# Attention beside a split-precision MLP on one core: probabilities turned by VectorE in 32x32 blocks instead of by TensorE, with the attention's slots moved

### What is the reference?

```python
s = SCALE * (q_c @ k_full.T); s -= s.max(-1)
a = exp(s); a /= a.sum(-1) + 1e-9
x = a @ v_full                        # 3072 x 512 over the heads
h = x @ w_in;  y = max(0.01*h, h) @ w_out           # MLP 1, d_ff 2048
h = y @ w2_in; out = g(h) @ w2_out                  # MLP 2, g a rational function
```

### Which lines change?

Tile 1's three groups (done in tile 0's slots) and tile 0's (prologue) keep TensorE's transposes and the old slots under the names EARLY_..., `scores_first`, `values_first`. For the 18 groups of tiles 2 to 7:

- Slots: group 0 of a tile has its scores in slot 15, two tiles ahead of its use in MLP 1, and its values in slot 4 of the next; group 1 scores in 5, values in 9; group 2 scores in 10, values in 14. x_hi and x_lo are written in slots 5, 10 and 14.
- VectorE no longer subtracts the maxima; it makes `-SCALE*max` (a 128x8 operation), and ScalarE runs eight activations of 64 columns that subtract, exponentiate and sum the rows (`loop_exp`, as `first_exp` did in the prologue), in place of one of 512 columns.
- One slot after the scores VectorE adds the epsilon, inverts, multiplies the probabilities in SBUF by the inverses, and turns half of them: four block transposes, each of 32 partitions x 256 elements. One slot later it turns the other half, four more. The TensorE transposes, ScalarE's copy of `probs_t` and VectorE's `sum_rows` and `normalise` are gone.
- `values` reads `probs_t` in the new layout: its row half is the head set `st`, which alternates with each matmul, and both of the pair write the same 32 PSUM partitions in two banks. `turn_values` transposes the values straight out of PSUM.
- `scores` goes through the heads so that two matmuls in a row use the same row half (before, the row half alternated with the head within each set); `half_of` changes this for all 24 groups.
- The next group's scores wait for `turned` (the values turned out of PSUM) and not for x_lo; tile 1's `save_probs_t` waits for x_lo instead, on ScalarE.
- The host lays out q, k and v accordingly. The loads, their order and what they wait for stay.

```diff
-SCORES_AT = {3: 0, 7: 1, 11: 2}
-TRANSPOSE_AT = {f + 1: g for f, g in SCORES_AT.items()}
-VALUES_AT = {f + 2: g for f, g in SCORES_AT.items()}
-SAVE_AT = {f + 3: g for f, g in SCORES_AT.items()}
+EARLY_SCORES = {3: 0, 7: 1, 11: 2}
+EARLY_TRANSPOSE = {f + 1: g for f, g in EARLY_SCORES.items()}
+EARLY_VALUES = {f + 2: g for f, g in EARLY_SCORES.items()}
+EARLY_SAVE = {f + 3: g for f, g in EARLY_SCORES.items()}
+EARLY = 2 * GPT
+AHEAD = 15
+SCORES_AT = {AHEAD: 0, 5: 1, 10: 2}
+TURN_AT = {f + 1: g for f, g in SCORES_AT.items()}
+TURN_REST_AT = {f + 2: g for f, g in SCORES_AT.items()}
+VALUES_AT = {4: 0, 9: 1, 14: 2}
+SAVE_AT = {5: 0, 10: 1, 14: 2}
...
     def half_of(st, j):
-        return (j + st) % 2
+        return (st + j // 2) % 2
     def q_of(b, st, j, c):
-        at = (2 * st + j // 2) * P + c * CHUNK
+        at = (2 * st + j % 2) * P + c * CHUNK
         r0 = DH * half_of(st, j)
         return grp[b][r0:r0 + DH, at:at + CHUNK]
...
+    def v_of(b, st, j, c):
+        at = Q_W + K_W + (c * SLOTS + j) * DH
+        return grp[b][DH * st:DH * (st + 1), at:at + DH]
+    def attention(t, f, at):
+        if f not in at:
+            return None
+        to = t + 2 if f >= AHEAD else t + 1
+        if t == 0 and to == 1 or to >= TILES:
+            return None
+        return GPT * to + at[f], to, at[f]
+    def early(t, f, at):
+        return GPT + at[f] if t == 0 and f in at else None
             def wait_scores(g, c, own_place=False):
                 pe.wait_ge(qk_loaded[ring(c)], loads(g, c, (Q_W + K_W) // 512))
                 if not own_place:
-                    pe.wait_ge(x_ready, g)
+                    pe.wait_ge(turned, g)
             def scores(c, at):
+                for cc in range(CPG):
+                    for u in range(2):
+                        for q in range(SLOTS):
+                            st, j = q // 2, 2 * u + q % 2
+                            last = nc.tensor.matmul(
+                                psum[CHUNK * q:CHUNK * (q + 1), at.bank + u, KEYS * cc:KEYS * (cc + 1)],
+                                q_of(ring(c), st, j, cc), k_of(ring(c), st, j, cc), start=True, stop=True)
+                last.then_inc(scores_ready, 1)
...
-            def wait_values(g, c):
+            def wait_values(g, c, own_place=False):
                 pe.wait_ge(v_loaded[ring(c)], loads(g, c, V_W // 512))
-                pe.wait_ge(probs_t_ready, g + 1)
+                if g < EARLY:
+                    pe.wait_ge(probs_t_ready, g + 1)
+                else:
+                    pe.wait_ge(probs_turned, g - EARLY + 1)
             def values(c, at):
+                for cc in range(CPG):
+                    for j in range(SLOTS):
+                        for st in range(SETS):
+                            q0 = (j % 2) * 2 * P + (j // 2 * CPG + cc) * CHUNK
+                            last = nc.tensor.matmul(
+                                at.loop_values_at[CHUNK * j:CHUNK * (j + 1), st, :, cc, :],
+                                at.probs_t[DH * st:DH * (st + 1), q0:q0 + CHUNK],
+                                v_of(ring(c), st, j, cc), start=True, stop=True)
+                last.then_inc(heads_ready, 1)
...
+                    first, turn = early(t, f, EARLY_SCORES), early(t, f, EARLY_VALUES)
+                    ahead, due = attention(t, f, SCORES_AT), attention(t, f, VALUES_AT)
...
+                        for g in (first, ahead and ahead[0]):
+                            if g is not None:
+                                wait_scores(g, g)
+                        for g in (turn, due and due[0]):
+                            if g is not None:
+                                wait_values(g, g)
+                    gemm1(n0 + f, f % NF, (tp + f // NF) % 2, last_tile and f >= NF, wait_for_next)
+                    if first is not None:
+                        scores_first(first, loop_att[first % GPT])
...
+                    if ahead:
+                        scores(ahead[0], loop_att[ahead[2]])
+                    if due:
+                        values(due[0], loop_att[due[2]])
                     gemm2_a(n0 + f - LAG, f - LAG, t)
...
+            def loop_exp(g, at):
+                act.wait_ge(shifted, g + 1)
+                for u in range(2):
+                    for c in range(CPG):
+                        n = CPG * u + c
+                        last = nc.scalar.activation(at.loop_probs[:, n, :], at.scores[:, u, c, :], ACT.Exp,
+                                                    scale=SCALE, bias=at.safe[:, n:n + 1],
+                                                    accum_out=at.loop_sums[:, n:n + 1])
+                last.then_inc(exp_ready, 1)
             def save_probs_t(g, at):
                 act.wait_ge(transposed, g + 1)
+                if g >= GPT:
+                    act.wait_ge(x_ready, g)
                 nc.scalar.copy(at.probs_t, psum[:, at.bank, :]).then_inc(probs_t_ready, 1)
...
+            def loop_maxima(g, gi, tp, t, at):
+                dve.wait_ge(scores_ready, g + 1)
+                edge = None
+                if tp == 0 and gi == 0:
+                    edge = at.scores[:, :, 0, N_MEM:N_MEM + LEFT]
+                if tp == 1 and gi == GPT - 1:
+                    edge = at.scores[:, :, CPG - 1, KEYS - RIGHT:KEYS]
+                if edge is not None:
+                    nc.vector.tensor_scalar(edge, edge, NEG, None, ALU.add).then_inc(masked, 1)
+                    dve.wait_ge(masked, t + 1)
+                first_maxima(g, at)
+            def turn_blocks(at, quarters):
+                for q in quarters:
+                    for h in range(2):
+                        to = CHUNK * (q // 2 * 2 + h)
+                        last = nc.vector.transpose(
+                            at.probs_t[to:to + CHUNK, (q % 2) * 2 * P:(q % 2 + 1) * 2 * P].rearrange("p (n k) -> p n k", k=CHUNK),
+                            at.loop_halves[CHUNK * q:CHUNK * (q + 1), :, h, :])
+                return last
+            def turn_probs(g, at):
+                dve.wait_ge(exp_ready, g + 1)
+                nc.vector.tensor_scalar(at.safe, at.loop_sums, SUM_EPS, None, ALU.add).then_inc(sums_ready, 2)
+                dve.wait_ge(sums_ready, 3 * g + 2)
+                nc.vector.reciprocal(at.loop_inv, at.safe).then_inc(sums_ready, 1)
+                dve.wait_ge(sums_ready, 3 * g + 3)
+                nc.vector.tensor_tensor(at.loop_probs, at.loop_probs,
+                                        at.loop_inv.unsqueeze(2).broadcast_to([P, SETS * CPG, KEYS]),
+                                        ALU.mult).then_inc(normalised, 1)
+                dve.wait_ge(normalised, g + 1)
+                turn_blocks(at, (0, 1))
+            def turn_probs_rest(at):
+                turn_blocks(at, (2, 3)).then_inc(probs_turned, 1)
+            def turn_values(g, at):
+                dve.wait_ge(heads_ready, g + 1)
+                nc.vector.transpose(at.probs_t.rearrange("p (s n) -> p s n", s=SETS), at.loop_values).then_inc(turned, 1)
+            def save_low(g, gi, b, at):
+                dve.wait_ge(xh_ready, g + 1)
+                cols = slice(P * gi, P * (gi + 1))
+                nc.vector.tensor_tensor(x_lo[:, b, :, cols], at.loop_heads, x_hi[:, b, :, cols].bitcast(F32),
+                                        ALU.subtract).then_inc(x_ready, 1)
...
+                    if attention(t, f, VALUES_AT):
+                        g, to, gi = attention(t, f, VALUES_AT)
+                        turn_values(g, loop_att[gi])
+                    if attention(t, f, SAVE_AT):
+                        g, to, gi = attention(t, f, SAVE_AT)
+                        save_low(g, gi, to % 2, loop_att[gi])
+                    if attention(t, f, SCORES_AT):
+                        g, to, gi = attention(t, f, SCORES_AT)
+                        loop_maxima(g, gi, to % 2, to, loop_att[gi])
+                    if attention(t, f, TURN_AT):
+                        g, to, gi = attention(t, f, TURN_AT)
+                        turn_probs(g, loop_att[gi])
+                    if attention(t, f, TURN_REST_AT):
+                        g, to, gi = attention(t, f, TURN_REST_AT)
+                        turn_probs_rest(loop_att[gi])
```

More of the change, by code:

```diff
@@ L486, in values @@
                                     at.probs_t[DH * c2:DH * (c2 + 1), q0:q0 + CHUNK],
[L487 removed]
+                                    first_v_of(ring(c), st, j, cp, c2), start=True, stop=True)
                 last.then_inc(heads_ready, 1)
@@ L560, in tile_a @@
                             pe.wait_ge(x_ready, GPT * t + 2 * GPT)
-                    g0, c0 = GPT * t + GPT, GPT * (tp + 1)
+                    first, turn = early(t, f, EARLY_SCORES), early(t, f, EARLY_VALUES)
+                    ahead, due = attention(t, f, SCORES_AT), attention(t, f, VALUES_AT)
                     def wait_for_next():
[L564 to L577, removed]
+                        for g in (first, ahead and ahead[0]):
```

(37 more changed lines are left out.)

65 lines of the change are left out of this document (38 added, 27 removed).

### Where does the old version spend its time?

How to read it: one execution, slowest core, us unless ns; L and a number is a source line. 1 busy time by engine, 2 the same in 40 slices (tenths; PEclk the granted TensorE clock), 3 DMA queues, 4 the chain that set the end, 5 groups by cost and what they waited for, 6 DMA issues and landing times.

```text
span 1151.1 us, 22841 instructions
## 1 busy us (share of the span) xinstructions
PE 1136.9 (99%) x8950; PEld 1066.0 (93%) x8950; DVE 741.6 (64%) x1385; ACT 565.9 (49%) x1184; POOL 132.6 (12%) x132
## 2 busy tenths in 40 slices
PE   7999999999999999999999999999999999999998
PEld 6999999999999999999999999999999999999996
DVE  5554444444445454443327888888888888888886
ACT  4223223323233332322227676676767667676765
POOL 4991120211202112100000000000000000000000
PEclk8999999999999999999999999999999999999999
DMA  7662434334434255210786010020201002020000
GB/s 265 198 201 102 169 108 156 130 114 157 163 131 154 74 184 175 83 56 2 285 278 241 1 65 18 1 83 1 83 1 71 13 1 83 1 83 1 28 1 28
DMA packets 44311, 114.77 MB, mean 100 GB/s; under 512 B 5040, under 2 KB 5168, under 8 KB 44208
## 3 DMA queue, kind: packets, MB, share of 16 engines
q1 hardware_dynamic: 44208, 113.33, 28.5%
HBM read 77.66 MB, written 35.65 MB: 98 GB/s over the span
## 4 chain that ended last, share of the span: by engine, by line
PE 95%; DVE 2%; ACT 1%; issue 1%; DMA 0%; SPq 0%; DVEq 0%
PE psum L512 15%; PE psum L514 15%; PE psum L513 15%; PE psum L527 8%; PE psum L546 8%; PE psum L547 8%; PE psum L545 8%; PE psum L528 7%; PE psum L529 7%; PE psum L484 2%; PE psum L461 1%; PE psum L469 1%; DVE g_lo L860 1%; DVE scratch L857 0%; ACT g_hi L688 0%
## 5 line engine op out<-in xcount | busy, mean ns | idle before, releaser
L512 PE MATMUL psum<-x_hi,w_hi 128*128 128x384 f32 x1020 | 342.5, 336 | 1.5 <-DVE x_lo L851 1.5
L514 PE MATMUL psum<-x_hi,w_lo 128*128 128x384 f32 x1020 | 342.6, 336 | 0.0
L513 PE MATMUL psum<-x_lo,w_hi 128*128 128x384 f32 x1020 | 341.6, 335 | 0.0
L857 DVE TENSOR_TENSOR scratch<-psum,scratch 128x384 f32<-128x384 f32 x128 | 71.3, 557 | 237.6 <-ACT scratch L682 236.9
L682 ACT ACTIVATE scratch<-psum 128x384 f32<-128x384 f32 x128 | 62.8, 491 | 279.2 <-PE psum L514 275.3
L512 PEld LDWEIGHTS psum<-x_hi,w_hi 128*128 128x128 f32 x1020 | 191.5, 188 | 8.4 <-issue 2.3
L513 PEld LDWEIGHTS psum<-x_lo,w_hi 128*128 128x128 f32 x1020 | 191.5, 188 | 5.4
L514 PEld LDWEIGHTS psum<-x_hi,w_lo 128*128 128x128 f32 x1020 | 191.4, 188 | 0.0
L527 PE MATMUL psum<-g_hi,w_hi 128*128 128x384 f32 x512 | 177.5, 347 | 0.0
L529 PE MATMUL psum<-g_hi,w_lo 128*128 128x384 f32 x512 | 171.3, 335 | 0.0
L528 PE MATMUL psum<-g_lo,w_hi 128*128 128x384 f32 x512 | 171.2, 334 | 0.0
(11 more groups left out here) (75 smaller groups left out, 1407.4 us busy)
## 6 DMA issues: line engine op xcount, KB each, us to landing
raw<-weights_in SPq DMA_DIRECT2D x64, 256.0 KB, 4.1
scratch<-groups_in SPq DMA_DIRECT2D x21, 768.0 KB, 6.1
scratch<-groups_in SPq DMA_DIRECT2D x21, 512.0 KB, 4.4
w_hi_scratch<-w_high SPq DMA_DIRECT2D x32, 256.0 KB, 4.1
w_lo_scratch<-raw SPq DMA_DIRECT2D x32, 256.0 KB, 4.5
w_hi<-w_hi_scratch SPq DMA_DIRECT2D x32, 256.0 KB, 3.6
w_lo<-w_lo_scratch SPq DMA_DIRECT2D x32, 256.0 KB, 4.5
x_hi_scratch<-x_hi SPq DMA_DIRECT2D x8, 768.0 KB, 3.3
```

Source lines behind the costliest of these rows:

```text
L512: nc.tensor.matmul(bank, hi, x_hi[:, b, k, :], start=(k == 0), stop=False)
L513: nc.tensor.matmul(bank, hi, x_lo[:, b, k, :], start=False, stop=False)
L514: last = nc.tensor.matmul(bank, lo, x_hi[:, b, k, :], start=False, stop=(k == KT - 1))
```

### What were the times without the change?

| | |
|---|---|
| median of 3 runs | 1152.62 us |
| the profiled execution's own time | 1152.93 us |
| its span, first to last instruction | 1151.1 us |
| mean granted TensorE clock | 0.997 |
| TensorE busy | 1136.9 us (99%) |
| VectorE / ScalarE / GpSimd busy | 741.6 / 565.9 / 132.6 us |

### What was predicted before the run?

TensorE, busy 99% of the span, bounds the kernel. Transposes -8.3, stalls -2.9 and GpSimd's stretching +0.8 give -10.4 us from the profiled 1152.93: 1142.5, or 1142.2 as median, range 1140.0 to 1147.2.

### Faster or slower?

The edit saved 0.91% of the run time.

The changed kernel takes 1142.32 us (median of 4 runs, 1142.06 to 1142.51), the kernel before 1152.61 beside it: 10.3 us less, a ratio of 0.9909 with a 95% interval of 0.9892 to 0.9926. The forecast was 1142.2 in a range of 1140.0 to 1147.2. The profiled execution took 1142.43 us against 1152.93, its span 1140.7 against 1151.1. Repeated later beside 17 runs of the kernel before, the changed kernel took 1142.55 against 1152.11: 9.6 us less, ratio 0.9919 (0.9906 to 0.9931).

A forecast was written before the change was run, and what follows sets the result against it.

The forecast's parts named there:

- TensorE bounds: On TensorE's chain, 18 groups lose their transposes at 0.46 us each, 8.3 us saved.
- Stalls, -2.9: TensorE's waits for x_lo and a late exponential go: 1.10 in tile 1, 0.75 in tile 4, 1.1 in tile 0.
- Order of small matmuls, 0: In scores and values blocks, the new orders of row halves cost nothing; blocks stay at 0.86 us.
- Rival 2: In values blocks, matmuls sharing PSUM partitions go one by one: 17.8 us back, 1160.0; chance 0.07.
- VectorE's turn: On VectorE, eight block transposes a group at 0.45 us, 3.6 us in two halves, off the chain while dates hold.
- Rival 1: Block transposes on VectorE take 0.71 us each; 4.8 us back over six tile ends, 1147.0; chance 0.14.
- the margin at the tile's end, 1.4 us: VectorE's first accumulator save is ready at 2.7 us after slot 18's start; the next tile's gemm2_a wants it at 4.1.
- The 0.8 us for stalls beside GpSimd: GpSimd bursts on slots 15 and 16 stretch VectorE operations: 0.8 us added in all, between 0 and 1.85.
- Loads and stores: No DMA added, loads land in time, store_y has 11 us to spare: 0, upper bound 2 us.
- Rival 3: The removed work was hidden and TensorE waits for VectorE in most slots: 1150 to 1154; chance 0.04.
- rival 4: No new stalls and a faster values block, up to 0.4 us less each of 18: 1135 to 1140; chance 0.05.

The follow-up runs named there:

- the run with half more: Changed kernel with every second block transpose of the probabilities done twice, the copy into a buffer nobody reads; 1153.49 us, 1.0009 of the kernel before.

### Why was the prediction right, point by point?

- *TensorE bounds.* Shown: 8.3 forecast for 18 sets of transposes, 18 x (2.46 - 2.00) = 8.3 in the traces, and 8.5 when they are put back.
- *Stalls, -2.9.* Measured 1.86 where I had 1.85, and 0.72 in tile 0 where I had 1.1: 2.6. That the wait on x_lo made most of them is shown by the run that changed it alone, 1.9 us of its trace.
- *Order of small matmuls, 0.* In the traces shown for both. The Trainium skill, "TensorE: Matmul & The Clock Gate", Part 3, has weight loads overlap only across row groups; in blocks of this size four orders gave 0.86 us each, so the rule showed in none. Rival 2 (values that serialise) falls with it.
- *VectorE's turn.* 0.45 us a block transpose forecast, 0.435 measured, 0.45 from start to start. Rival 1 (0.71 each) falls; but the run with half more, 1.8 us more work a group where this rival has 2.1, shows that it would have cost more than I gave it: 1153.5 and not 1147.0. There the prediction's working failed in one term, **the margin at the tile's end, 1.4 us, which was 0.1 to 1.0 at the six ends**: I had put GpSimd's stretching at 0.8 us of the run's time, as a cost by itself. It cost some 0.2 us directly, at the ends of tiles 3 and 5, and otherwise took 0.8 to 0.9 us of the margin (tile 1). The forecast held although this margin was all but gone, which is luck in part.
- *The 0.8 us for stalls beside GpSimd* were hardly spent. In the profiled pair that is made up by 0.4 less in tile 0 than I had taken and by a start 0.5 us slower, of which I had said nothing. So the sum of 10.4 agrees better than its terms do, and part of that is luck: the repetition has 9.6.
- *Loads and stores.* None showed. The one that is near is the tile's store (I had put 11 us between it and x_hi in slot 5), as the run with x_lo in slot 4 found.
- *Rival 3* (the work was hidden anyway) is refuted by the transposes put back, rival 4 (still faster values) by 0.86 us in each order.

### What carries over to other kernels?

Where one engine is the bound, price a piece of its work by the distance between starts in the chain, in a slot with and one without it; that gave 0.46 us, and it came true 18 times. Before moving work to an engine that is "31% idle", write out its dates at the tightest place and subtract the stretching that other engines cause there: half more of the moved work undid the whole gain. And the slots decide more than the operations: the same work with the values three slots behind their scores, not four or five, took 55 us longer.

### What was not expected of the hardware?

- A pause of TensorE of 2.4 us at a full clock was followed, when it had started again, by about 4 us mostly at the lower level; in the kernel with three slots of distance, which paused 18 times, the lower clock cost an estimated 10 us beside the pauses. With half more of the turn, whose longest pause is 1.3 us, the clock stayed at 1.00 from 100 to 500 us.
- A 128x8 `tensor_scalar` on VectorE took up to 1.26 us beside GpSimd, 0.17 without; block transposes of 32 x 256 never took more than 0.45 us in the profiles.
